# Turning W_tok with 32x32 blocks and VectorE instead of TensorE, and beginning the second half of a fused kernel inside its first half

## The chip, the cores and the metric

The kernel runs on one core of a Trainium2 chip. The metric is the device time of one execution in microseconds. Engine names are those of the profile: PE is TensorE (matmul), PEld its weight load, DVE VectorE, ACT ScalarE, POOL GpSimd, SP the engine that only issues most of the DMAs here.

## What is computed

Three blocks in a row on inputs of batch 4, 8 heads, 768 tokens, head size 48 (so 384 channels):

```
attention:  state = f * state + k v^T ;  y = q state            (gated, token by token, per head)
mix 1:      u = x + (x^T U V)^T ;  x2 = u + relu(u w_ch1) w_ch2
mix 2:      theta = x2 w_theta ;  zr = x2 cos(theta) ;  zi = x2 sin(theta)
            y[t] = sum_s w_tok_r[t,s] zr[s] + w_tok_i[t,s] zi[s]
            u = x2 + y ;  out = u + relu(u w_ch)
```

All inputs are float32. w_tok_r and w_tok_i, together "W_tok", are 768x768 each. Their sum runs over s, which must lie on the partitions of both operands of a matmul, so both matrices are needed transposed.

## The kernel before

**Two halves.** The first half does attention and mix 1, the second mix 2; between them x2 goes through DRAM (`x2_dram`). Each engine has one program written out by hand as a list of steps that all engines walk through in the same order, and semaphores tie them together. A product of two float32 matrices is made of three passes: both are split into a high part (float32r) and the rest, and helper `three` (L1117 to L1121) issues high x high, high x low, low x high. So nearly all matmuls stand under L1119, L1120 and L1121, whatever the stage, 128x128 weights by 384 columns; their tiles tell the stages apart.

**First half, last batch.** `iteration(B - 1)` gives its order: `UP0` (12 steps `up`, w_ch1 on token half 0, 9 matmuls each), `DN[0]` (9 steps `dn`, w_ch2, 12 matmuls each; three steps make one tile of 128 tokens), `UP1` (12 steps `up` on token half 1) and `DN[1]` (9 steps `dn`). The results of `up` and of a `dn` tile go through three PSUM banks in turn, `ring_m` (banks 0, 1, 4): PE waits for the bank that DVE emptied three fills before. For `up` ACT takes the high part (`hh`, L712) and DVE the low one (`hl`, L952); for a `dn` tile DVE adds it to `u_tile` (L957) and ACT issues the store of x2 (L716).

**Preparing mix 2.** A step of the list `W_MIX` is ("w", matrix, k, half): PE transposes three 128x128 squares of `tok_raw` into a PSUM bank (L1282), ACT writes the high part to `wth` (L724) and DVE the low part to `wtl` (L965), both out of that bank. There are 24 such steps. For a token tile k of a batch, step X is PE's transposition of `xa` (L1303) with `xth` (L753) and `xtl` (L985); H is the product with w_theta, 9 matmuls, with five DVE instructions behind it that fold the angle (L993 to L1006); S is ACT's |angle| and two sines (L735 to L741) and POOL's two products `zf` (L638); Z is ACT's `zh` (L746) and POOL's `zl` (L648). Step ("M", k, m) is 6 matmuls: W_tok times z of tile k into output tile m, over the six banks `mixed`; 36 of them make a batch.

`FRONT_UNDER` (12 steps of w_tok_r, X0 to X2, H0, H1, S0) is spread between the steps of `DN[1]`. `FRONT` (12 steps of w_tok_i, S1, H2, Z0, Z1, S2) comes behind the first half. `second(last)` then gives each batch: for tile k the six M steps, with X, H, S of tile k+3 and Z of tile k+2 in between.

**Waits at the border.** The loads of `tok_raw`, whole matrices, and of `theta_raw` wait on SP for the last attention output (`pe_y`) and for step `TAIL[-1]` of the last batch (L519). POOL's first `zf` waits for the end of the first half (`pe_m`), its first `zl` for the last W transposition (`pe_w`). PE waits ahead of `FRONT` for the last `dn` tile, and behind it for all 24 low parts. These waits stand where tiles of the second half lie on memory of the first.

Of the kernel before, what the change touches and what calls it, by code (L numbers as in the profile page):

```python
# [219 lines left out]
def program(nc, q, k, v, f_logit, U, V, w_ch1, w_ch2, w_theta, w_tok_r, w_tok_i, w_ch, out):  # L220
# [4 lines left out]
    with ctx:  # L225
# [83 lines left out]
        with two:  # L309
            wth, wtl = [], []  # L310
            for n in range(2):
                wth.append(sb(f"wth{n}", [P, C, S], F32R, two))
                wtl.append(sb(f"wtl{n}", [P, C, S], F32R, two))
# [1125 lines left out]
```

## Time and profile before

| | |
|---|---|
| median of 3 executions | 756.02 us (753.25 to 757.35) |
| the profiled execution | 755.32 us, of which the span shown by the profile is 753.6 us |
| PE busy | 696.0 us, 92% |
| DVE busy | 432.2 us, 57% |
| ACT busy | 287.0 us, 38% |
| POOL busy | 123.0 us, 16% |
| chain that ended last | PE 61%, SPq 16%, DVE 13%, ACT 5% |

The page is read from the top: who is busy, then the chain that ended last, then the stretches in which the busiest engine is not busy or its clock is down. A matmul's duration on the page overlaps that of the next, so pace is read from the starts.

### The profile page before, as it was taken

The numbers are of one execution on the slowest core, as the hardware profiler recorded it, in microseconds if no ns is written. First come the engines' busy times: TensorE is split into PE (matmuls) and PEld (weight loads), VectorE is DVE, ScalarE is ACT, GpSimd is POOL, SyncE is SP. The second block draws the span as 40 slices with busy tenths as digits, with TensorE's granted clock in tenths as the row PEclk, the third lists the DMA queues.
The fourth block names the chain that finished last, engine by engine and source line by source line (L and its number), as shares of the span: only waits on it lengthen the run. The fifth ranks groups of instructions, "written<-read, shape, count | busy, mean of one in ns | idle before, by whom it ended". The sixth has DMA issues, their size and how long they took to land.

```text
span 753.6 us, 13451 instructions
## 1 busy us (share of the span) xinstructions
PE 696.0 (92%) x5418; PEld 665.7 (88%) x5418; DVE 432.2 (57%) x854; ACT 287.0 (38%) x464; POOL 123.0 (16%) x120
## 2 busy tenths in 40 slices
PE   4886977988999999999999999989999999999998
PEld 3663966877999999999989999979999999999998
DVE  5976574882657885666862413564455455456324
ACT  5772353450453551454531302363232332233211
POOL 1008600000000000000000000026442442443330
PEclk9996898998999999999999999998999999999999
DMA  9897345444502544405100360031004004003101
GB/s 136 147 218 237 46 48 87 76 48 64 84 16 42 85 65 58 71 4 89 26 2 22 132 246 10 12 117 41 22 21 137 21 11 155 24 12 96 32 1 63
DMA packets 182735, 53.20 MB, mean 71 GB/s; under 512 B 163760, under 2 KB 180656, under 8 KB 182672
## 3 DMA queue, kind: packets, MB, share of 16 engines
q1 hardware_dynamic: 179216, 47.62, 31.2%
q10 hardware_dynamic: 3456, 4.72, 1.7%
q8 instruction: 43, 0.70, 0.4%
q14 instruction: 20, 0.16, 0.1%
HBM read 42.86 MB, written 9.44 MB: 69 GB/s over the span
## 4 chain that ended last, share of the span: by engine, by line
PE 61%; SPq 16%; DVE 13%; ACT 5%; issue 3%; DMA 1%; ACTq 0%; DVEq 0%
PE bank L1119 17%; PE bank L1121 17%; PE bank L1120 17%; SPq L448 13%; PE bank L1303 2%; PE bank L1163 2%; DVE decay L858 2%; DVE hl L952 1%; SPq L488 1%; DVE kd L868 1%; PE bank L1193 1%; ACT L671 1%; PE bank L1187 1%; DVE qd L879 1%; DVE qd L884 1%
## 5 line engine op out<-in xcount | busy, mean ns | idle before, releaser
L638 POOL TENSOR_TENSOR zf<-xa,sincos 128x384 f32<-128x384 f32 x48 | 49.2, 1045 | 522.7 <-PE bank L1121 411.0
L1119 PE MATMUL bank<-uth,w1h 128*128 128x384 f32 x288 | 99.1, 344 | 4.0 <-DVE hl L952 2.8
L1119 PE MATMUL bank<-zh,wth 128*128 128x384 f32 x288 | 100.5, 349 | 0.0
L1119 PE MATMUL bank<-w2h,hh 128*128 128x384 f32 x288 | 99.4, 345 | 0.0
L1120 PE MATMUL bank<-zl,wth 128*128 128x384 f32 x288 | 97.5, 338 | 0.0
L1121 PE MATMUL bank<-zh,wtl 128*128 128x384 f32 x288 | 97.5, 338 | 0.0
L1120 PE MATMUL bank<-utl,w1h 128*128 128x384 f32 x288 | 96.9, 337 | 0.0
L1121 PE MATMUL bank<-uth,w1l 128*128 128x384 f32 x288 | 96.9, 337 | 0.0
L1121 PE MATMUL bank<-w2h,hl 128*128 128x384 f32 x288 | 96.5, 335 | 0.0
L1120 PE MATMUL bank<-w2l,hh 128*128 128x384 f32 x288 | 96.4, 335 | 0.0
L712 ACT ACTIVATE hh<-bank 128x384 fp32r<-128x384 f32 x96 | 46.7, 488 | 114.2 <-PE bank L1121 114.2
L952 DVE SCALAR_TENSOR_TENSOR hl<-bank,hh 128x384 fp32r<-128x384 f32 x96 | 52.4, 550 | 59.4 <-ACT hh L712 59.4
L1119 PEld LDWEIGHTS bank<-uth,w1h 128*128 128x128 f32 x288 | 54.5, 189 | 5.8 <-DVE hl L952 3.7
L1120 PEld LDWEIGHTS bank<-zl,wth 128*128 128x128 f32 x288 | 55.1, 191 | 0.0
L1119 PEld LDWEIGHTS bank<-w2h,hh 128*128 128x128 f32 x288 | 54.1, 188 | 1.1 <-issue 0.9
L1119 PEld LDWEIGHTS bank<-zh,wth 128*128 128x128 f32 x288 | 55.0, 191 | 0.0
L1121 PEld LDWEIGHTS bank<-zh,wtl 128*128 128x128 f32 x288 | 54.9, 191 | 0.0
L1120 PEld LDWEIGHTS bank<-utl,w1h 128*128 128x128 f32 x288 | 54.6, 190 | 0.0
L1121 PEld LDWEIGHTS bank<-uth,w1l 128*128 128x128 f32 x288 | 54.5, 189 | 0.0
L1120 PEld LDWEIGHTS bank<-w2l,hh 128*128 128x128 f32 x288 | 54.2, 188 | 0.0
L1121 PEld LDWEIGHTS bank<-w2h,hl 128*128 128x128 f32 x288 | 54.1, 188 | 0.0
L648 POOL TENSOR_TENSOR zl<-zf,zh 128x768 fp32r<-128x768 f32 x24 | 44.1, 1840 | 22.9 <-ACT zh L746 21.0
(140 smaller groups left out, 1280.5 us busy)
## 6 DMA issues: line engine op xcount, KB each, us to landing
v_in<-in_v_dram SPq DMA_DIRECT2D x24, 192.0 KB, 3.7
w_raw<-in_moe_w_ch_dram SPq DMA_DIRECT2D x6, 768.0 KB, 15.5
x_spill<-u_tile ACTq DMA_DIRECT2D x24, 192.0 KB, 2.2
xa<-x_spill SPq DMA_DIRECT2D x24, 192.0 KB, 3.7
xr<-x_spill SPq DMA_DIRECT2D x24, 192.0 KB, 3.3
out_dram<-out_t SPq DMA_DIRECT2D x24, 192.0 KB, 2.1
gate_raw<-in_f_logit_dram SPq DMA_DIRECT2D x3, 1152.0 KB, 9.5
f_blk<-in_f_logit_dram SPq DMA_DIRECT2D x72, 32.0 KB, 2.2
```

The source lines that it names most:

```text
L448: sp.dma_start(dst[32 * i:32 * i + 32, p, 8 * half:8 * half + 8, 0:wide], rows.rearrange("(j r) d -> r j d", r=32)).then_inc(loaded[half], 16)
L488: sp.dma_start(w2_raw[:, ks, :], w_ch2.rearrange("(k p) n -> p k n", p=P)[:, ks, :]).then_inc(s_w2[n], 16)
L638: ins = pool.tensor_tensor(zf[:, k % 2, i, :], xa[:, k % C, :], sincos[k % 2][:, i, :], ALU.mult)
L648: pool.tensor_tensor(zl[:, k % C, :, :], zf[:, k % 2, :, :], zh[:, k % C, :, :].bitcast(FP32), ALU.subtract).then_inc(pool_zl, 1)
L712: act.activation(hh[:, step[2], :], ring_m[n % MB][:, 0:TT], ACT.Relu).then_inc(act_hi, 1)
L858: ins = dve.tensor_tensor_scan(g, g, cap[:, :], 1.0, ALU.mult, ALU.min)
L952: dve.scalar_tensor_tensor(hl[:, f, :], got[:, 0:TT], 0.0, hh[:, f, :].bitcast(FP32), ALU.max, ALU.subtract).then_inc(dve_m, 1)
L1119: pe.matmul(out_ap, wh, xh, start=start, stop=False)
L1120: pe.matmul(out_ap, wh, xl, start=False, stop=False)
L1121: return pe.matmul(out_ap, wl, xh, start=False, stop=stop)
L1163: ins = pe.matmul(to[j][:, p * P:(p + 1) * P], kd[rows, slot, p, :], qd[rows, slot, p, :], start=True, stop=True)
L1303: ins = pe.transpose(to[:, kk * P:(kk + 1) * P], src[:, kk * P:(kk + 1) * P], ident[:, :])
```

## The change

- SP loads each W_tok matrix with 24 DMAs instead of one. Each writes 32 partitions, and its 768 pieces are 32 floats long: a 32x32 block of the matrix goes to the place of its mirror block. w_tok_r no longer waits for `TAIL[-1]`; `theta_raw` and w_tok_i behind it do. The loads of `xa` wait for the end of `UP1` (`UPS_DONE`).
- DVE transposes every 32x32 block in place, 128x768 per instruction (step `wt`, 12 of them); ACT then writes the high part out of SBUF (step `wh`, 128x768) and DVE the low part (same step). PE's 24 W steps are gone, and with them the waits on `pe_w`.
- A list `W_UNDER` (th, 6 wt of w_tok_r, 6 wh of w_tok_r, 6 wt of w_tok_i) is spread over `DN[0] + UP1`. `FRONT_AT` puts X0 to X2, H0 to H2, S0, S1, Z0 and wh(1,0) between the steps of `DN[1]`; `FRONT` is empty. The other five wh of w_tok_i, Z1, S2 and the split of w_ch go into `second` of the first batch.
- The memory map of the second half is another: `wth`, `zh`, `zl` are in two pieces, so that the early pieces lie on memory that is free by then. POOL's first `zf` waits for `UPS_DONE`.
- The waits of PE ahead of and behind `FRONT` are gone. In their place M(0, m) of the first batch waits for its bank where that is one of `ring_m`, and each M(k, 0) of the first batch for the low part of w_tok_i, column k. `mixed` begins with banks 5, 6, 7.

```diff
+W_UNDER = [("th", 0)]
+W_UNDER += [("wt", 0, k) for k in range(C)] + [("wh", 0, k) for k in range(C)] + [("wt", 1, k) for k in range(C)]
+
+FRONT_AT = [[], [("X", 0)], [("X", 1)], [("H", 0), ("wh", 1, 0)], [("H", 1), ("S", 0)], [("X", 2)], [("Z", 0), ("S", 1)],
+            [("H", 2)], []]
+FRONT_UNDER = [s for steps in FRONT_AT for s in steps]
+FRONT = []
...
-        under = spread(DN[1][:-2], FRONT_UNDER, cost) + DN[1][-2:]
-        return [(0, s) for s in UP0 + DN[0] + UP1 + under]
+        under = [x for n, s in enumerate(DN[1]) for x in [s] + FRONT_AT[n]]
+        return [(0, s) for s in UP0 + spread(DN[0] + UP1, W_UNDER, PE_NS) + under]
...
+            if begins and k == 0:
+                out += ahead("X") + [("wh", 1, 1), ("Z", 1), ("S", 2)] + mix[0:4] + ahead("H") + [("wh", 1, 2)]
+                out += mix[4:5] + ahead("Z", k + AHEAD - 1) + ahead("S") + mix[5:6]
+                continue
             out += ahead("X") + ahead("Z", k + AHEAD - 1) + mix[0:3] + ahead("H")
+            if begins:
+
+                out += [("wh", 1, k + 2)] if k + 2 < C else [("ch", 0)]
...
-            sp.wait_ge(dve_r, r_done(B - 1, TAIL[-1]))
-            sp.dma_start(tok_raw[0][:, :, :], w_tok_r.rearrange("(k p) n -> p k n", p=P)).then_inc(s_tok[0], 16)
-            sp.dma_start(tok_raw[1][:, :, :], w_tok_i.rearrange("(k p) n -> p k n", p=P)).then_inc(s_tok[1], 16)
-            sp.dma_start(theta_raw[:, :, :], w_theta.rearrange("(k p) n -> p k n", p=P)).then_inc(s_theta, 16)
+            for n, src in enumerate((w_tok_r, w_tok_i)):
+                for kk in range(C):
+                    for i in range(4):
+                        cols = slice(kk * P + 32 * i, kk * P + 32 * i + 32)
+                        sp.dma_start(tok_raw[n][32 * i:32 * i + 32, kk, :].rearrange("r (j c) -> r j c", c=32),
+                                     src[:, cols].rearrange("(j r) c -> r j c", r=32)).then_inc(s_tok[n], 16)
+                if n == 0:
+                    sp.wait_ge(dve_r, r_done(B - 1, TAIL[-1]))
+                    sp.dma_start(theta_raw[:, :, :], w_theta.rearrange("(k p) n -> p k n", p=P)
+                                 ).then_inc(s_theta, 16)
...
+            sp.wait_ge(pe_m, UPS_DONE)
             for kk in range(C):
                 sp.wait_ge(s_x2[kk], 16)
                 load_x2(0, kk)
...
                 if isinstance(b, int) and b == 0 and k == 0:
-                    pool.wait_ge(pe_m, NM * B)
+                    pool.wait_ge(pe_m, UPS_DONE)
...
-                if isinstance(b, int) and b == 0 and k == 0:
-                    pool.wait_ge(pe_w, len(W_INDEX))
+                if b == 0 and k == EARLY:
+                    pool.wait_ge(pe_m, NM * B)
...
+                elif step[0] == "wh":
+                    _, w, k = step
+                    if (w, k) == (1, 1):
+                        act.wait_ge(pe_m, NM * B)
+                    act.wait_ge(dve_wt, C * w + k + 1)
+                    act.activation(wth(w, k), tok_raw[w][:, k, :], ACT.Copy).then_inc(act_tw, 1)
...
+                kind, w, k = step
+                if kind == "wt":
+                    dve.wait_ge(s_tok[w], 16 * 4 * C)
+                    dve.transpose(tok_raw[w][:, k, :], tok_raw[w][:, k, :]).then_inc(dve_wt, 1)
+                else:
+                    dve.wait_ge(act_tw, C * w + k + 1)
+                    dve.tensor_tensor(wtl[w][:, k, :], tok_raw[w][:, k, :], wth(w, k).bitcast(FP32), ALU.subtract
+                                      ).then_inc(dve_w, 1)
...
+                        if b == 0:
+                            pe.wait_ge(dve_w, C + k + 1)
+                    if b == 0 and k == 0 and mixed[m] in ring_m:
+                        pe.wait_ge(dve_m, NM * B + M_FREE)
...
-            pe.wait_ge(dve_m, NM * B + M_FREE)
-
             for step in FRONT:
                 second_pe(0, step, 0)
-            pe.wait_ge(dve_w, len(W_INDEX))
             for b in range(B - 1):
-                for step in second(False):
+                for step in second(False, b == 0):
                     second_pe(b, step, 1)
```

**PE's order at the border.** This is the kernel before, from the last three matmuls of the last `dn` step on: 12 W transpositions, H2 (one of its three weight tiles is shown), 24 W transpositions, X3 and the first matmuls of M(0, 0).

```order
L1119 MATMUL bank<-w2h,hh 128x384
L1120 MATMUL bank<-w2l,hh 128x384
L1121 MATMUL bank<-w2h,hl 128x384
L1282 MATMUL bank<-ident,tok_raw 128x128 x12
L1119 MATMUL bank<-thh,xth 128x384
L1120 MATMUL bank<-thl,xth 128x384
L1121 MATMUL bank<-thh,xtl 128x384
...
L1282 MATMUL bank<-ident,tok_raw 128x128 x24
L1303 MATMUL bank<-ident,xa 128x128 x3
L1119 MATMUL bank<-zh,wth 128x384
```

And this is the kernel after, from the same three matmuls on.

```order
L1155 MATMUL bank<-w2h,hh 128x384
L1156 MATMUL bank<-w2l,hh 128x384
L1157 MATMUL bank<-w2h,hl 128x384
L1326 MATMUL bank<-ident,xa 128x128 x3
L1155 MATMUL bank<-zh_early,wth 128x384
L1156 MATMUL bank<-zl_early,wth 128x384
L1157 MATMUL bank<-zh_early,wtl 128x384
L1155 MATMUL bank<-zh_early,wth_first 128x384
```

Between the last `dn` matmul and the first M matmul only X3 is left; H2 moved ahead, and the W transpositions are no longer on PE.

**DVE's order under DN[0] and UP1.** Before, three `u_tile` additions and twelve `hl` follow each other, and the W work begins behind them, under `DN[1]`:

```order
L952 SCALAR_TENSOR_TENSOR hl<-bank,hh 128x384 x7
L957 TENSOR_TENSOR u_tile<-bank,u_tile 128x384 x3
L952 SCALAR_TENSOR_TENSOR hl<-bank,hh 128x384 x12
L965 TENSOR_TENSOR wtl<-bank,wth 128x384
L969 TENSOR_TENSOR thl<-theta_raw,thh 128x1152
```

After, the W work stands among them (`thl`, then transpositions and low parts of w_tok_r; the first of the six transpositions of w_tok_i comes behind the sixth `hl` of `UP1`):

```order
L994 TENSOR_TENSOR thl<-theta_raw,thh 128x1152
L1005 STREAM_TRANSPOSE tok_raw<-tok_raw 128x768
L988 TENSOR_TENSOR u_tile<-bank,u_tile 128x384
L1005 STREAM_TRANSPOSE tok_raw<-tok_raw 128x768 x3
...
L983 SCALAR_TENSOR_TENSOR hl<-bank,hh 128x384
L1008 TENSOR_TENSOR wtl<-tok_raw,wth 128x768
L983 SCALAR_TENSOR_TENSOR hl<-bank,hh 128x384 x2
L1005 STREAM_TRANSPOSE tok_raw<-tok_raw 128x768
```

What moved: every `hl` that PE's ring of three banks waits for now has a W instruction ahead of or behind it, and the first `wt` of either matrix carries DVE's wait for its 24 loads.

## Rows read from the trace of the kernel before

**Rows 1.** The page, first part: busy time of each engine.

```profile
PE 696.0 (92%) x5418; PEld 665.7 (88%) x5418; DVE 432.2 (57%) x854; ACT 287.0 (38%) x464; POOL 123.0 (16%) x120
```

**Rows 2.** Windows: stretch, busy PE, PEld, DVE, ACT, POOL, granted clock, DMA share, GB/s.

```profile
460.00:470.00 10.00, 10.00 (x60) 10.00 (x59) 3.34 (x6) 3.33 (x7) 0.00 (x0) 1.00 0.00 0
505.00:510.00 5.00, 1.35 (x10) 0.72 (x7) 4.91 (x10) 4.79 (x11) 3.17 (x3) 0.97 0.98 350
510.00:515.00 5.00, 4.51 (x15) 4.51 (x16) 2.66 (x3) 1.85 (x3) 4.97 (x4) 0.50 0.00 2
```

**Rows 3.** Timeline of PE around the border: start, duration, instruction, idle before.

```profile
472.54 0.34 PE L1119 MATMUL bank<-w2h,hh 128*128 128x384 f32 x1
...
474.63 1.15 PE L1282 MATMUL bank<-ident,tok_raw 128*128 128x128 f32 x9
...
499.29 0.34 PE L1121 MATMUL bank<-w2h,hl 128*128 128x384 f32 x1
500.28 1.53 PE L1282 MATMUL bank<-ident,tok_raw 128*128 128x128 f32 x12 [0.65 <-DVE u_tile L957]
...
507.25 1.01 PE L1282 MATMUL bank<-ident,tok_raw 128*128 128x128 f32 x6 [1.91 <-DVE wtl L965]
...
511.05 0.67 PE L1119 MATMUL bank<-zh,wth 128*128 128x384 f32 x1
...
516.76 0.34 PE L1119 MATMUL bank<-thh,xth 128*128 128x384 f32 x1
...
521.47 0.49 PE L1303 MATMUL bank<-ident,xa 128*128 128x128 f32 x3
```

**Rows 4.** Groups of DVE by shape: count, busy us, mean ns, idle before.

```profile
L952 DVE SCALAR_TENSOR_TENSOR hl<-bank,hh 128x384 fp32r<-128x384 f32 x96 | 52.4, 550 | 59.4 <-ACT hh L712 59.4
L879 DVE STREAM_TRANSPOSE qd<-q_blk 128x512 f32<-128x512 f32 x18 | 12.7, 705 | 0.3
L1103 DVE TENSOR_TENSOR chl<-ch_raw,chh 128x1152 fp32r<-128x1152 f32 x1 | 1.8, 1751 | 1.0 <-ACT chh L806 1.0
L969 DVE TENSOR_TENSOR thl<-theta_raw,thh 128x1152 fp32r<-128x1152 f32 x1 | 1.4, 1358 | 0.5 <-ACT thh L728 0.5
```

**Rows 5.** Groups of ACT and POOL by shape, same columns.

```profile
L746 ACT ACTIVATE zh<-zf 128x768 fp32r<-128x768 f32 x24 | 20.4, 848 | 32.3 <-POOL zf L638 32.1
```

```profile
L638 POOL TENSOR_TENSOR zf<-xa,sincos 128x384 f32<-128x384 f32 x48 | 49.2, 1045 | 522.7 <-PE bank L1121 411.0
L648 POOL TENSOR_TENSOR zl<-zf,zh 128x768 fp32r<-128x768 f32 x24 | 44.1, 1840 | 22.9 <-ACT zh L746 21.0
```

**Rows 6.** Timeline of PE: the last attention output of the last batch.

```profile
392.07 0.42 PE L1193 MATMUL bank<-v_in,scores 128*64 128x48 f32 x8
```

**Rows 7.** SP's queue: one wait in total, times, longest; then two rows of its timeline.

```profile
SPq L519 <- DVE utl L940: 62.3, 1, 62.3
```

```profile
425.69 0.37 SPq L520 DMA_DIRECT2D tok_raw<-in_moe_w_tok_r_dram  x1
426.69 2.40 SPq L522 DMA_DIRECT2D theta_raw<-in_moe_w_theta_dram  x1
```

**Rows 8.** DMA queue q1: packets, MB, share of 16 engines; from 259.2 to 267.6 and from 2 to 12 us.

```profile
q1 hardware_dynamic: 4184, 0.38, 37.3%
```

```profile
q1 hardware_dynamic: 8979, 1.70, 136.6%
```

**Rows 9.** Loads of xa (L528): us from issue to landing.

```profile
DMA to landing us min/median/max: 2.3/3.7/14.7
```

**Rows 10.** Timelines of DVE and ACT: the angle behind H0, the sines of S0.

```profile
485.33 0.56 DVE L993 TENSOR_SCALAR turn<-bank 128x384 f32<-128x384 f32 x1 [1.69 <-PE bank L1121]
...
487.92 0.36 DVE L1006 TENSOR_SCALAR angle<-angle 128x384 f32<-128x384 f32 x1
```

```profile
495.90 0.53 ACT L735 ACTIVATE fold<-angle 128x384 f32<-128x384 f32 x1
...
498.18 0.60 ACT L741 ACTIVATE sincos<-fold,halfpi 128x384 f32<-128x384 f32 x1
```

More of the change, by code:

```diff
@@ L185, in later, with second @@
     return not isinstance(batch, int) or batch > 0
-def second(last):
+def second(last, begins=False):
     out = []
@@ L309, in program @@
         with two:
[L310 to L313, printed above, removed]
+            xa = sb("xa", [P, C, DM], FP32, two)
+            xth = sb("xth", [P, NXS, KD, P], F32R, two)
+            xtl = sb("xtl", [P, NXS, KD, P], F32R, two)
+            turn = sb("turn", [P, DM], FP32, two)
+            angle = sb("angle", [P, NXS, DM], FP32, two)
+            fold = sb("fold", [P, DM], FP32, two)
@@ L317, in program @@
                 tok_raw = [sb(f"tok_raw{n}", [P, C, S], FP32, raw) for n in range(2)]
+            wtl = [sb(f"wtl{n}", [P, C, S], F32R, two) for n in range(2)]
+            wth0 = sb("wth0", [P, C, S], F32R, two)
+            thh = sb("thh", [P, KD, DM], F32R, two)
+            with ExitStack() as raw:
                 theta_raw = sb("theta_raw", [P, KD, DM], FP32, raw)
-            zh = sb("zh", [P, C, 2, DM], F32R, two)
-            zl = sb("zl", [P, C, 2, DM], F32R, two)
-            turn = sb("turn", [P, DM], FP32, two)
@@ L332, in program @@
-            xth = sb("xth", [P, NXS, KD, P], F32R, two)
-            xtl = sb("xtl", [P, NXS, KD, P], F32R, two)
-            ch_raw = sb("ch_raw", [P, KD, DM], FP32, two)
-            sincos.append(sb("sincos1", [P, 2, DM], FP32, two))
-            zf = sb("zf", [P, NXS, 2, DM], FP32, two)
+            thl = sb("thl", [P, KD, DM], F32R, two)
+            gap = sb("gap", [P, DM], FP32, two)
+            xr = sb("xr", [P, C, DM], FP32, two)
+            with ExitStack() as raw:
+                ch_raw = sb("ch_raw", [P, KD, DM], FP32, raw)
@@ L1101, in _ @@
                 second_dve(0, step, 0)
-            dve.wait_ge(act_ch, 1)
-            dve.tensor_tensor(chl[:, :, :], ch_raw[:, :, :], chh[:, :, :].bitcast(FP32), ALU.subtract
-                              ).then_inc(dve_ch, 1)
             for b in range(B - 1):
-                for step in second(False):
+                for step in second(False, b == 0):
                     second_dve(b, step, 1)
@@ L1271, in mix_mlp @@
                 ins.then_inc(pe_m, 1)
-            def w_transposed(step):
-                _, w, k, half = step
-                n = W_INDEX[step]
-                if k == 0 and half == 0:
-                    pe.wait_ge(s_tok[w], 16)
-                before = [m for s, m in W_INDEX.items() if m < n and w_bank(s) == w_bank(step)]
-                if before:
-                    pe.wait_ge(dve_w, before[-1] + 1)
-                for i in range(TI):
-                    ins = pe.transpose(bank[w_bank(step)][:, i * P:(i + 1) * P],
-                                       tok_raw[w][:, TI * half + i, k * P:(k + 1) * P], ident[:, :])
-                ins.then_inc(pe_w, 1)
             def second_pe(b, step, phase):
@@ L1403, in _ @@
                     mix_mlp(B - 1, step)
-            pe.wait_ge(dve_m, NM * B + M_FREE)
             for step in FRONT:
                 second_pe(0, step, 0)
-            pe.wait_ge(dve_w, len(W_INDEX))
             for b in range(B - 1):
-                for step in second(False):
+                for step in second(False, b == 0):
                     second_pe(b, step, 1)
```

93 lines of the change are left out of this document (45 added, 48 removed).

## The prediction, made before the changed kernel ran

> **What bounds the kernel now.** I read the page first: PE is busy for 92% of the span [rows 1], so time comes from fewer PE instructions, from PE's gaps or from its clock. Then the windows around the border of the halves. In the last batch (460 to 470 us) PE is full at clock 1.00, while DVE and ACT work a third of the time: there is room for them, none on PE. Behind the first half the picture turns: from 505 to 510 us PE is busy 1.35 of 5 us and DVE and ACT nearly all the time; from 510 to 515 us PE works again but with granted clock 0.50, the lower of its two levels (1.2 instead of 2.4 GHz), right behind those idle us [rows 2]. The timeline of PE gives the marks: DN[1] starts at 472.54 us, its last matmul at 499.29, M(0,0) at 511.05, H3 at 516.76, X4 at 521.47; the named waits are for `wtl`, the W chain through PSUM [rows 3].
>
> **The sum on PE.** The stretch from 472.54 to 521.47, 48.93 us, holds the same products in both kernels: 108 matmuls of DN[1], 36 of H0 to H3, 36 of M(0,*), and X0 to X3 with 3 transpositions each; before, 72 W transpositions too. The pace at full clock is 0.174 us (12 matmuls from 472.54 to 474.63). A transposition: nine in 1.15 us, less the tail of the last, about 0.17 (0.34 long at a pace of 0.17), over nine: 0.11 us [rows 3].
> - after: 180 x 0.174 + 12 x 0.11 = 31.3 + 1.3 = 32.6 us;
> - so 48.9 - 32.6 = 16.3 us can go. Its parts: 72 x 0.11 = 7.9 us of W transpositions; the 18 matmuls from 511.05 to 516.76 took 5.71 us instead of 3.13, so 2.6 us of low clock; the remaining 5.8 us are PE's gaps between 499.5 and 511.
>
> I take off 0.5 us of it for the first X and small gaps at the new order's joints (X0 is nearly late, below): 15.8 us. From X4 on the order is as before and PE is full, so the rest of the span stays. If the idle stretch goes, I see nothing left ahead of M(0,0) to drop the clock.
>
> **What hides the work that was moved.** *Transpositions on DVE.* 12 of 128x768. The trace has 128x512 at 705 ns [rows 4]; by width 1.06 us, at least 0.7. Low parts from SBUF: 1358 ns for 1152 columns gives 0.91 for 768. UP1 lasts 12 x 9 x 0.174 = 18.8 us. DVE has there 12 `hl` of 0.55, six `wt` and three `wh`: 6.6 + 6.4 + 2.7 = 15.7 us. It fits, and one `hl` late by 1 us is covered: with three banks PE comes back two fills (3.1 us) after an `up` ends, and ACT and DVE need about 1.1 us for it. In DN[0] DVE has only three additions. ACT's high part (848 ns, [rows 5]) goes the same way. Cost on the path: 0; without that cover 1 us per `wt`.
>
> *Loads.* SP has been waiting since 425.7 - 62.3 = 363.4 us [rows 7]; attention's last output starts at 392.07 [rows 6], so w_tok_r is issued from about 392.5. A matrix is 24 x 768 = 18,432 packets of 128 bytes. Two rows give their price [rows 8]: 4184 block packets (64 and 128 bytes) held 16 engines for 37.3% of 8.4 us, that is 0.75 ns per packet if the queue were full, and 8979 packets of 192 bytes passed in 10 us, 1.11 ns each. So 14 to 20.5 us per matrix; I take 20, the saturated row. w_tok_r is there by about 415; DVE asks for it behind DN[0]'s second step, near 438. w_tok_i is issued from 426 (behind theta) and is there by about 448. DVE asks for it behind the sixth `hl` of UP1: 472.54 - 18.8 = 453.7, plus 6 x 1.57, plus 1.1, 464 us. Cover 16 us, and 3 more until PE's ring runs dry.
>
> The Trainium skill speaks against these loads: "DMA: Bandwidth & Descriptors", section "Specifications", puts the least transfer for line rate at 512 bytes and says that below it the engine reads, modifies and writes. The trace agrees that small packets are slow (1.70 MB in 10 us with 192-byte ones, [rows 8]), and the sum would be the same by the page, as long as the loads land under the cover; if they don't, it is rival C.
>
> *xa.* Its six loads waited for nothing near; now they are issued only when UP1 ends, t0 = 472.5. X0 stands behind two `dn` steps, t0 + 4.2; landing takes 2.3 to 14.7, median 3.7 us [rows 9]. At the median X0 waits for nothing, with 0.3 us to spare; the first of six should be among the quick ones. Longest case: 10.7 us.
>
> *The chain that M(0,0) hangs on.* PE reaches H0's end at t0 + 10.7 (48 `dn` matmuls, X0, X1, H0) and M(0,0) at t0 + 24.8. The angle takes 485.33 to 488.28, 3.0 us, the sines with their table load 495.90 to 498.78, 2.9 us [rows 10]; POOL's two `zf` 2.1, `zh` 0.85, `zl` 1.84 [rows 5]. The sum is 10.7 us, and ACT must also do dn5's store and `xth` in between, which wait for DVE (about 1 us): `zl` of tile 0 is ready at t0 + 22. Slack some 3 us. For tile 1 the same walk gives `zl` at t0 + 31 for a wait at t0 + 33.
>
> **The rivals.**
> *A, the forecast: all gaps close.* 755.3 - 15.8 = 739.5 us. The profiled time is 0.7 under the median of the three runs, so the same sum on the median gives 740.2; I keep 739.5, as either is inside the spread. For it: PE full under DN[1] already, and each cover above is larger than its bound. 737 to 742.
>
> *B, the border still waits.* X0 waits for its load, or POOL and DVE slow each other and M(0,0) or M(1,0) waits for `zl`. The row that speaks for it: `chl`, beside POOL's `zf`, took 1751 ns where `thl` of the same shape, with POOL idle, took 1358 [rows 4]. The low parts of w_tok_i are new work of that kind in the first tiles. If POOL's first `zf` and `zl` took twice as long, 3.9 us against a slack of 3, one to two us are lost: 741.5. If xa landed as in the longest row, 10.7 us: 750. So 742 to 750.
> [...]
>
> *D, no measurable gain.* The work moves and another wait takes its place, for 12.5 to 20 us. That needs a stall of DVE as in C, but shorter: w_tok_i landing between about 478 and 486.
>
> *C, slower than before.* Place: DVE's wait for w_tok_i in UP1. With it DVE's later `hl` are blocked, so PE stops at the tenth `up` (453.7 + 9 x 1.57 = 467.8). Price: if each of the 24 DMAs held SP as long as `theta_raw` did, 2.40 us [rows 7], the last lands at 426.7 + 57.6 + 2 = 486, and with one `wt` and one `hl` PE goes on at 487.9: 20 us lost, 759.5 us. It decides from a landing at 482 on, that is 3.0 ns per packet, against 0.75 to 1.11 in the rows. Against it: `theta_raw` was issued 1 us behind two whole matrices, so its 2.40 us are the wait for a full queue, which ends as fast as packets pass. For it: the pieces come from matrix rows 32 apart, a pattern that none of the rows shows.
>
> **How the numbers follow.** Chances: A 0.74, B 0.15, D 0.04, C 0.07. The predicted time is A's, 739.5 us. A alone spans 737 to 742; up to 748, most of B is taken in, which makes about 0.8. A difference of 0.5%, 3.8 us, is what a measurement of this kernel can tell from none: faster by more (below 752.2) in A and B, 0.89; within it D, 0.04; slower C, 0.07.
>
> **What the profile would show.** No 128x128 transposition of `tok_raw` on PE and 12 STREAM_TRANSPOSE of 128x768 near 1.06 us. The `tok_raw` DMAs of w_tok_i landing ahead of 464 us, about 20 us behind their issue. No idle of PE in UP1. DN[1] still starting near 472.5; M(0,0) near 497.5, X4 near 505.5, clock 1.00 throughout. Waits of PE for `xa` (X0) and for `zl` under 1 us together. Wrong would be the sum if DN[1] started late (C or D), if the clock fell all the same, or if tiles 3 to 5 of the first batch waited for low parts of w_tok_i.

## The result and the profile after

| | median | executions | ratio to before |
|---|---|---|---|
| before, same chip | 754.71 us | 753.25 to 757.35 (4) | |
| after | 742.47 us | 741.30 to 743.97 (4) | 0.984 (0.982 to 0.986) |
| after, again on another chip | 743.50 us, before 755.46 | 742.95 to 746.21 (5) | 0.985 (0.983 to 0.988) |

The change makes the kernel 12.2 us faster. The forecast was a gain of 15.8 us, to 739.5 us in all. The profiled execution took 741.3 us, its span 739.6.

The page of the kernel after, busy time of each engine; it answers to [rows 1]. PE lost 72 transpositions and 10.8 us of busy time, and DVE gained 10.4 us:

```profile
PE 685.2 (93%) x5346; PEld 656.3 (89%) x5346; DVE 442.6 (60%) x854; ACT 286.3 (39%) x452; POOL 121.9 (16%) x120
```

The timeline of PE, kernel after, as in [rows 3]: start of DN[1], X0, the last `dn` matmul, X3, M(0,0), X4, the last matmul ahead of H4, H4, the fifteenth and sixteenth matmul from there, and X5.

```profile
470.97 0.33 PE L1155 MATMUL bank<-w2h,hh 128*128 128x384 f32 x1
...
475.14 0.49 PE L1326 MATMUL bank<-ident,xa 128*128 128x128 f32 x3
...
495.24 0.34 PE L1157 MATMUL bank<-w2h,hl 128*128 128x384 f32 x1
495.42 0.49 PE L1326 MATMUL bank<-ident,xa 128*128 128x128 f32 x3
495.66 0.42 PE L1155 MATMUL bank<-zh_early,wth 128*128 128x384 f32 x1
...
503.56 0.49 PE L1326 MATMUL bank<-ident,xa 128*128 128x128 f32 x3
...
506.87 0.34 PE L1157 MATMUL bank<-zh_early,wtl 128*128 128x384 f32 x1
509.40 0.45 PE L1155 MATMUL bank<-thh,xth 128*128 128x384 f32 x1 [2.19 <-DVE xtl L1024]
...
513.46 0.38 PE L1157 MATMUL bank<-zh_early,wtl 128*128 128x384 f32 x1
513.68 0.33 PE L1155 MATMUL bank<-zh_early,wth 128*128 128x384 f32 x1
...
515.76 0.49 PE L1326 MATMUL bank<-ident,xa 128*128 128x128 f32 x3
```

DN[1] began 1.57 us earlier than in the trace of before, though PE has the same work up to it; in a second trace of the same code it began at 472.70. So the border is measured from the start of DN[1]:

| from the start of DN[1] to | before | after | gain |
|---|---|---|---|
| M(0,0) | 38.5 us | 24.7 us | 13.8 us |
| X4 | 48.9 us | 32.6 us | 16.3 us |
| X5 | 57.1 us | 44.8 us | 12.3 us |
| end of the span | 281.1 us | 268.6 us | 12.5 us |

The 16.3 us of the forecast are there at X4. One tile later 4.0 are gone again, and nothing changes behind that. The next matmul was due at 506.87 + 0.17 = 507.04 and started at 509.40, 2.36 us late, and then 15 matmuls took 4.28 us (509.40 to 513.68) instead of 15 x 0.174 = 2.61: 1.67 us more.

X5 of before, in PE's timeline of that kernel:

```profile
529.60 0.49 PE L1303 MATMUL bank<-ident,xa 128*128 128x128 f32 x3
```

Windows of the kernel after, columns as in [rows 2]. DVE's load under UP1 (460 to 470) rose from 3.34 to 7.71 us with PE still full. The clock was 1.00 up to 510 us and, where [rows 2] had 0.50 for 5 us, fell to 0.53 and 0.61 for some 4 us:

```profile
460.00:470.00 10.00, 10.00 (x60) 10.00 (x59) 7.71 (x11) 3.35 (x7) 0.00 (x0) 1.00 0.00 0
500.00:510.00 10.00, 7.80 (x46) 7.45 (x45) 6.19 (x7) 4.40 (x8) 6.92 (x6) 1.00 0.67 235
...
510.00:512.00 2.00, 2.00 (x9) 2.00 (x8) 0.00 (x0) 1.46 (x2) 0.99 (x2) 0.53 0.18 44
512.00:514.00 2.00, 2.00 (x9) 2.00 (x8) 1.83 (x3) 0.12 (x1) 1.34 (x1) 0.61 0.15 55
514.00:516.00 2.00, 2.00 (x15) 1.97 (x14) 1.86 (x4) 0.61 (x2) 0.00 (x0) 1.00 0.00 0
```

**What H4 waited for.** PE waits ahead of H4 for `xtl` (L1024), the low part of X4. Three timelines of the kernel after show the chain back from there: DVE, ACT, POOL.

```profile
501.67 0.56 DVE L1032 TENSOR_SCALAR turn<-bank 128x384 f32<-128x384 f32 x1 [2.06 <-PE bank L1157]
502.26 1.21 DVE L1035 TENSOR_SCALAR turn<-turn 128x384 f32<-128x384 f32 x1
...
504.76 1.88 DVE L1045 TENSOR_SCALAR angle<-angle 128x384 f32<-128x384 f32 x1
506.57 0.95 DVE L1008 TENSOR_TENSOR wtl<-tok_raw,wth_rest 128x768 fp32r<-128x768 f32 x1
508.79 0.56 DVE L1024 TENSOR_TENSOR xtl<-bank,xth 128x384 fp32r<-128x384 f32 x1 [1.28 <-ACT xth L786]
```

```profile
506.74 0.53 ACT L768 ACTIVATE fold<-angle 128x384 f32<-128x384 f32 x1 [2.60 <-DVE angle L1045]
507.36 0.52 ACT L772 ACTIVATE sincos<-angle 128x384 f32<-128x384 f32 x1
507.78 0.60 ACT L774 ACTIVATE sincos<-fold,halfpi 128x384 f32<-128x384 f32 x1
508.29 0.47 ACT L786 ACTIVATE xth<-bank 128x384 fp32r<-128x384 f32 x1
```

```profile
501.27 1.99 POOL L667 TENSOR_TENSOR zf<-xa,sincos 128x384 f32<-128x384 f32 x2
504.22 2.21 POOL L677 TENSOR_TENSOR zl_early<-zf,zh_early 128x768 fp32r<-128x768 f32 x1 [0.96 <-ACT zh_early L779]
```

X4 is in PSUM at 504.05 (503.56 + 0.49), but its high part `xth` stands on ACT behind S3, the sines of tile 3, and S3 waits for the angle of tile 3 on DVE. That angle is late for two reasons that the rows show. H3 stands behind four M steps in this first tile, not three as elsewhere, so its chain begins one step, 1.04 us, later. And L1045, which takes 0.36 us in all but two of the 24 tiles, took 1.88 and ended 0.2 us behind POOL's `zl` of tile 2 (504.22 + 2.21 = 506.43). L1035 (1.21 us) ended likewise behind `zf`, but that is not new: the same instruction (L996 there) took between 0.36 and 1.69 us in the kernel before, with the same mean of 893 ns as after. DVE's groups of the kernel before:

```profile
L996 DVE TENSOR_SCALAR turn<-turn 128x384 f32<-128x384 f32 x24 | 21.4, 893 | 0.8
L1006 DVE TENSOR_SCALAR angle<-angle 128x384 f32<-128x384 f32 x24 | 9.3, 388 | 0.8
```

The Trainium skill ("SBUF — State Buffer", section "Who interferes with whom") says that a `tensor_scalar` can enter a mode, where its operands meet the conditions of that mode, in which DVE contends with GpSimd for a port pair that the two share, and that whoever issues first holds the pair for its whole instruction. The two rows agree with that: L1045 started 0.5 us behind `zl`, and L1035 while `zf` was running, and both ended 0.2 us behind it.

**Covers that held.** SP's queue of the kernel after, then two rows of DVE:

```profile
390.94 18.32 SPq L545 DMA_DIRECT2D tok_raw<-in_moe_w_tok_r_dram  x24
...
424.48 17.93 SPq L545 DMA_DIRECT2D tok_raw<-in_moe_w_tok_i_dram  x24
471.17 2.73 SPq L556 DMA_DIRECT2D xa<-x_spill  x6
```

```profile
L1005 DVE STREAM_TRANSPOSE tok_raw<-tok_raw 128x768 f32<-128x768 f32 x12 | 11.3, 961 | 0.0
L1008 DVE TENSOR_TENSOR wtl<-tok_raw,wth 128x768 fp32r<-128x768 f32 x6 | 5.6, 948 | 1.4 <-ACT wth L761 1.3
```

The transpositions (L1005) have 0.0 us of idle before them: no load was late. The first one of w_tok_i began at 462.8. These loads took this long to land, from the issue:

```profile
DMA to landing us min/median/max: 2.4/3.6/5.3
```

The last was issued at 441.7, so it was there by 447.0. PE's named waits of the whole stretch from 392 us on are two, and the longer is the one described:

```profile
PE bank L1155 <- DVE xtl L1024: 2.2, 1, 2.2
PE bank L1326 <- DVE xr L1018: 0.2, 1, 0.2
```

### The profile page after: what moved, and what is told of

It is laid out like the page before. It is cut to its first block, busy times and chain, and to the rows that moved or that the text cites. A ratio compares the mean times of both kernels' runs of the same rounds, so it can differ in the third digit from the quotient of the medians.

```text
span 739.6 us, 13346 instructions
## 1 busy us (share of the span) xinstructions
PE 685.2 (93%) x5346; PEld 656.3 (89%) x5346; DVE 442.6 (60%) x854; ACT 286.3 (39%) x452; POOL 121.9 (16%) x120
## 4 chain that ended last, share of the span: by engine, by line
PE 58%; SPq 22%; DVE 11%; ACT 4%; issue 3%; DMA 1%; ACTq 0%; DVEq 0%
SPq L470 19%; PE bank L1155 17%; PE bank L1157 17%; PE bank L1156 17%; PE bank L1326 2%; SPq L510 2%; DVE decay L889 1%; PE bank L1199 1%; DVE hl L983 1%; PE bank L1223 1%; PE bank L1229 1%; DMA v_in<-in_v_dram 1%; DVE scores L932 1%; DVE kd L899 1%; PE bank L1271 1%
## 5 line engine op out<-in xcount | busy, mean ns | idle before, releaser
L1157 PE MATMUL bank<-zh_early,wtl 128*128 128x384 f32 x144 | 48.4, 336 | 0.0
L1157 PE MATMUL bank<-zh_late,wtl 128*128 128x384 f32 x144 | 48.3, 335 | 0.0
L1032 DVE TENSOR_SCALAR turn<-bank 128x384 f32<-128x384 f32 x24 | 13.4, 557 | 55.0 <-PE bank L1157 55.0
L768 ACT ACTIVATE fold<-angle 128x384 f32<-128x384 f32 x24 | 12.6, 524 | 75.9 <-DVE angle L1045 75.9
L1229 PE MATMUL bank<-v_in,scores 128*64 128x48 f32 x768 | 38.3, 229 | 2.7 <-DMA v_in<-in_v_dram 2.7
L1223 PE MATMUL bank<-state,qd 128*64 128x96 f32 x320 | 31.2, 274 | 9.8 <-DMA v_in<-in_v_dram 9.4
L1199 PE MATMUL bank<-qd,kd 64*128 64x128 f32 x384 | 29.8, 297 | 10.8 <-DVE kd L916 7.1
```

Of the source, the lines that this page charges most:

```text
L1157: return pe.matmul(out_ap, wl, xh, start=False, stop=stop)
L1199: ins = pe.matmul(to[j][:, p * P:(p + 1) * P], kd[rows, slot, p, :], qd[rows, slot, p, :], start=True, stop=True)
L1223: pe.matmul(bank_y[toks, 2 * D * p:2 * D * (p + 1)], qd[:, slot, p, toks], state[:, p, :], start=True, stop=False)
L1229: ins = pe.matmul(bank_y[toks, D * h:D * (h + 1)], scores[:, j, p, toks], v_in[:, c % 3, h, :], start=(c == 0), stop=(c == 0 or j == 1))
```

## The experiments

Theory T1: the border gained what was worked out, and 4 us were lost again by one chain (H3's place, POOL holding L1045, S3 ahead of X4's high part), 2.4 us as a wait and 1.7 us as low clock behind it. Rival T2: the missing 3.6 us are spread over the second half (more DVE work, other banks), or lie in the first. All kernels are the kernel after with the edit shown. Where the code ahead of DN[1] is unchanged, DN[1] begins between 471 and 474.6 us, so the runs are also compared by the time from the start of DN[1] to the end of the span, 268.6 us in the kernel after.

### One link of the chain at a time

**h3early**: H3 behind three M steps, as in the other tiles.

```diff
-                out += ahead("X") + [("wh", 1, 1), ("Z", 1), ("S", 2)] + mix[0:4] + ahead("H") + [("wh", 1, 2)]
-                out += mix[4:5] + ahead("Z", k + AHEAD - 1) + ahead("S") + mix[5:6]
+                out += ahead("X") + [("wh", 1, 1), ("Z", 1), ("S", 2)] + mix[0:3] + ahead("H") + [("wh", 1, 2)]
+                out += mix[3:5] + ahead("Z", k + AHEAD - 1) + ahead("S") + mix[5:6]
```

> The changed kernel with H3 put behind the third M step of tile 0 instead of the fourth. Theory: the 2.4 us that PE stood ahead of H4 (506.9 to 509.4 us) are one chain, H3, the five angle instructions on DVE (slowed by POOL), S3 on ACT, and behind it on ACT the high part of X4; and the low clock behind it, 15 matmuls in 4.3 instead of 2.6 us, comes from that stall. With H3 1.04 us earlier its first SBUF-only instruction starts ahead of POOL's zf of tile 2 and is not held: angle ready near 503.5, xtl of X4 near 506.2, ahead of the 507.0 at which PE wants it. So no stall, no low clock, span 735.6 us, that is 4 us less. Rival 1, that the low part of w_tok_i column 2, which stands ahead of xtl on DVE, is what is late: 1 us less only, stall 1.3 us. Rival 2, that xa of tile 4 or POOL alone sets it: nothing changes.

Measured: 741.0 us (738.78 to 742.79), ratio 0.981 (0.979 to 0.983). The wait ahead of H4 is gone, the clock stays at 1.00, and X5 comes at +41.0 us from the start of DN[1] instead of +44.8. One tile later a small one appears. PE's timeline of h3early, H5:

```profile
519.49 0.45 PE L1155 MATMUL bank<-thh,xth 128*128 128x384 f32 x1 [0.37 <-DVE xtl L1024]
```

With H3 1.04 us earlier L1035 of tile 3 takes 0.36 us and L1045 1.06, so this one move also takes away most of what POOL held. From DN[1] to the end: 266.6 us, 2.0 us less, where 4 were expected. X5 to X7 took 17.4 us instead of 16.3, and X7 to T0 (the first transposition of a finished tile `xr`) 11.3 instead of 10.6: that is where the other 1.8 us went. What changed there is L1035 again, which now runs beside POOL's `zl`: 1.91, 1.66 and 1.66 us in tiles 4 to 6, where the kernel after has 0.86, 0.55 and 0.96. DVE's timeline of h3early, tile 4:

```profile
513.17 1.91 DVE L1035 TENSOR_SCALAR turn<-turn 128x384 f32<-128x384 f32 x1
```

**x4first**: S3 moved behind X4, so that `xth` comes ahead of the sines on ACT.

```diff
-                out += mix[4:5] + ahead("Z", k + AHEAD - 1) + ahead("S") + mix[5:6]
+                out += mix[4:5] + ahead("Z", k + AHEAD - 1) + mix[5:6]
                 continue
-            out += ahead("X") + ahead("Z", k + AHEAD - 1) + mix[0:3] + ahead("H")
+            out += ahead("X") + [("S", 3)] * (begins and k == 1)
+            out += ahead("Z", k + AHEAD - 1) + mix[0:3] + ahead("H")
```

> The changed kernel with S3 (the sines of tile 3) behind X4 on every engine, the rest as it was. Theory (chain H3, angle, S3, X4's high part): X4's high part is made at 504.2 us at once, but DVE makes its low part behind the angle of tile 3 (506.6) and the low part of w_tok_i column 2 (507.5): xtl at 508.1, H4 at 508.1, stall 1.1 us instead of 2.4, so 1.3 us less, and up to 3 us less if the clock stays up. If ACT's order had no part in it: stall 2.4 us as before.

Measured: 742.19 us (741.62 to 743.21), ratio 0.984 (0.982 to 0.985). The wait ahead of H4 fell from 2.19 to 0.83 us, another of 0.51 us came one tile later, X5 came at +41.9 us, and DN[1] to the end took 267.5 us. The move takes away 1.4 of the 2.2 us; the rest stays, since `xtl` still stands on DVE behind the late angle (L1045 took 1.88 us again).

**zl2late**: only POOL is touched; its `zl` of tile 2 waits until DVE has done the angle of tile 3.

```diff
+                if b == 0 and k == 2:
+                    pool.wait_ge(dve_ang, 4)
```

> The changed kernel with one wait more: POOL's zl of tile 2 waits until DVE has finished the angle of tile 3. Only who works beside whom changes. Theory that POOL holds DVE's SBUF-only tensor_scalar up: L1045 of tile 3 takes 0.36 us instead of 1.88, the angle is ready near 505.1 us, xtl of X4 near 507.7, stall 0.7 us instead of 2.4; L1035 of tile 3 stays at 1.2 us, as it stands beside zf. If the 1.88 us had another cause: no change of it, and stall 2.4 us.

Measured: 741.34 us (741.14 to 741.77), ratio 0.983 (0.981 to 0.984). DVE's timeline of zl2late, the angle of tile 3, and PE's, H4:

```profile
504.19 1.21 DVE L1037 TENSOR_SCALAR turn<-turn 128x384 f32<-128x384 f32 x1
...
506.69 0.36 DVE L1047 TENSOR_SCALAR angle<-angle 128x384 f32<-128x384 f32 x1
```

```profile
509.81 0.45 PE L1157 MATMUL bank<-thh,xth 128*128 128x384 f32 x1 [0.68 <-DVE xtl L1026]
```

With POOL's `zl` out of the way the instruction takes 0.36 us instead of 1.88, and the wait shrinks by just that, 2.19 - 1.52 = 0.67. The other one, still beside `zf`, takes 1.21 as before. So it is shown that POOL's instruction stretches DVE's. After a wait of 0.68 us the clock stayed at 1.00, and X5 comes at +41.7 us. From DN[1] to the end: 266.6 us, as in h3early.

**allthree**: H3 early, and wh(1,2) and S3 behind X4.

```diff
-                out += ahead("X") + [("wh", 1, 1), ("Z", 1), ("S", 2)] + mix[0:4] + ahead("H") + [("wh", 1, 2)]
-                out += mix[4:5] + ahead("Z", k + AHEAD - 1) + ahead("S") + mix[5:6]
+                out += ahead("X") + [("wh", 1, 1), ("Z", 1), ("S", 2)] + mix[0:3] + ahead("H")
+                out += mix[3:5] + ahead("Z", k + AHEAD - 1) + mix[5:6]
                 continue
-            out += ahead("X") + ahead("Z", k + AHEAD - 1) + mix[0:3] + ahead("H")
+            out += ahead("X") + [("wh", 1, 2), ("S", 3)] * (begins and k == 1)
+            out += ahead("Z", k + AHEAD - 1) + mix[0:3] + ahead("H")
```

> The changed kernel with H3 behind the third M step, S3 behind X4, and the split of w_tok_i column 2 behind X4 too. Theory: no stall of PE from the border to the end of batch 0, granted clock 1.00 throughout, span 735.6 us, time about 4 us under the changed kernel, near 738 us. If the clock fell for another reason than the stall: a stretch with clock near 0.5 stays and the gain is 2.4 us.

Measured: 742.17 us (738.88 to 742.67), ratio 0.982 (0.980 to 0.984), DN[1] to the end 266.4 us. X5 comes at +40.75 us: 44.8 - 40.75 is the whole 4.0 us. But the same chain now bites one tile later, as DVE's and PE's timelines of allthree show:

```profile
514.61 1.88 DVE L1046 TENSOR_SCALAR angle<-angle 128x384 f32<-128x384 f32 x1
```

```profile
519.26 0.44 PE L1156 MATMUL bank<-thh,xth 128*128 128x384 f32 x1 [0.35 <-DVE xtl L1025]
```

All four speak for T1 and against T2: each of the three links, changed alone, leaves a wait of 0.83 us or less ahead of H4, no low clock follows, and X5 comes 2.9 to 3.8 us earlier. So the links don't add up; one of them is enough for most of the loss. They also show that a good part of the 4 us is only passed on. In h3early, x4first, zl2late and allthree alike X6 to X7 takes 8.5 to 8.6 us, where the kernel after needs 8.1 and PE is full: in h3early the first matmuls of H6 and H7 start some 0.3 us late, with L1035 at 1.7 us. No run tests that by itself, but whfirst below has L1035 at 0.36 us in all these tiles and 8.1 us from X to X.

### What the parts of the change are worth

**after_again**: the kernel after, unchanged, beside the next three.

> The changed kernel once more, for a tight interval. 742 to 743 us; M(0,0) 24.7 us behind the start of DN[1]; the stall ahead of H4 again, 2.2 to 2.4 us, with the low clock behind it.

Measured: 743.5 us (742.95 to 746.21), before 755.46. M(0,0) at +24.7 us, the wait ahead of H4 2.20, X5 at +44.8: the loss belongs to the order and comes in every trace of it.

**no_early**: H2, S1 and Z0 back behind the first half, with PE's and POOL's waits for its end; H1 and S0 stand two and three `dn` steps later. Block loads and DVE's transpositions stay.

```diff
-FRONT_AT = [[], [("X", 0)], [("X", 1)], [("H", 0), ("wh", 1, 0)], [("H", 1), ("S", 0)], [("X", 2)], [("Z", 0), ("S", 1)],
-            [("H", 2)], []]
+FRONT_AT = [[], [("X", 0)], [("X", 1)], [("H", 0), ("wh", 1, 0)], [], [("X", 2)], [("H", 1)], [("S", 0)], []]
-FRONT = []
+FRONT = [("S", 1), ("H", 2), ("Z", 0)]
...
-                    pool.wait_ge(pe_m, UPS_DONE)
+                    pool.wait_ge(pe_m, NM * B)
...
+            pe.wait_ge(dve_m, NM * B + M_FREE)
```

> The changed kernel with the early begin taken back: H2, S1 and Z0 behind the first half, PE waiting there for the last dn tile and POOL's first zf for the end of the first half, as in the kernel before; loads and DVE transpositions stay. The gain of the changed kernel at the border is 12.3 us, of which 7.9 are PE's transpositions. Theory: behind the last dn matmul come the wait for u_tile (1 us), H2, then POOL's zf (2.1), zh (0.85), zl (1.84) from the end of the first half on: M(0,0) about 5.5 us behind the last dn matmul instead of 0.4, less H2's 1.6 us of work, so 3.5 us of idle and some 2.5 us of low clock: 6 us slower than the changed kernel, if the stall at H4 goes or stays the same. If the transpositions alone carried the gain: within 2 us of it.

Measured: 748.45 us (748.14 to 749.29), ratio 0.991 (0.989 to 0.993). The gap is back. PE's timeline of no_early at M(0,0), and the window behind it:

```profile
502.52 0.66 PE L1154 MATMUL bank<-zh_early,wth 128*128 128x384 f32 x1 [4.14 <-issue]
```

```profile
505.00:510.00 5.00, 5.00 (x21) 5.00 (x20) 0.15 (x1) 0.96 (x2) 3.79 (x3) 0.63 0.73 254
```

So of the 12.2 us, 7.0 come from W_tok leaving PE (755.46 - 748.45; the forecast had 72 x 0.11 = 7.9 for the instructions) and 5.0 from the early begin (748.45 - 743.5, same chip). Both are what is left at the end. At X4, from the start of DN[1], the two parts are 8.2 us each (48.9 before, 40.8 in no_early, 32.6 after): in no_early PE waits only 0.19 us ahead of H4, so of the 4 us that the kernel after loses there the early begin bears nearly all.

**wi_thrice**: w_tok_i is loaded three times over, each pass behind the one before; rival C made to happen.

```diff
-                for kk in range(C):
+                for turn_no, kk in [(x, y) for x in range(3 if n else 1) for y in range(C)]:
+                    if turn_no and kk == 0:
+                        sp.wait_ge(s_tok[n], 16 * 4 * C * turn_no)
...
-                    dve.wait_ge(s_tok[w], 16 * 4 * C)
+                    dve.wait_ge(s_tok[w], 16 * 4 * C * (3 if w else 1))
```

> The changed kernel with w_tok_i loaded three times, one after the other, so that its last piece lands about 3 x 20 us behind 424.5, near 485 us, instead of near 444. By the prediction's rival C: DVE stands at its first w_tok_i transposition from about 463 us, PE at the tenth up of UP1, 467 us, and goes on at about landing + 1.6: 19 to 20 us of stall, time 760 us. The load of xa comes later too (SP's queue), landing + 3 us, hidden behind the delayed UP1. If the cover were larger than worked out (DVE's wait not reaching PE): under 10 us.

Measured: 764.67 us (one execution). DVE's and PE's timelines of wi_thrice:

```profile
485.95 0.98 DVE L1007 STREAM_TRANSPOSE tok_raw<-tok_raw 128x768 f32<-128x768 f32 x1 [21.53 <-DMA tok_raw<-in_moe_w_tok_i_dram]
```

```profile
487.43 0.69 PE L1157 MATMUL bank<-uth,w1h 128*128 128x384 f32 x1 [19.45 <-DVE hl L985]
```

A load that ends at 485.9 stops PE for 19.45 us in UP1, as rival C had it for 486 (20 us). Some 2 us of low clock came on top (granted clock 0.50 from 486 to 492 us), which rival C's price lacked. Its place and price are shown; in the kernel after the load ends 16 us ahead of its use, and C does not happen.

**wt_thrice**: every 32x32 transposition done three times.

```diff
-                    act.wait_ge(dve_wt, C * w + k + 1)
+                    act.wait_ge(dve_wt, 3 * (C * w + k + 1))
...
-                    dve.transpose(tok_raw[w][:, k, :], tok_raw[w][:, k, :]).then_inc(dve_wt, 1)
+                    for n in range(3):
+                        if n:
+                            dve.wait_ge(dve_wt, 3 * (C * w + k) + n)
+                        dve.transpose(tok_raw[w][:, k, :], tok_raw[w][:, k, :]).then_inc(dve_wt, 1)
```

> The changed kernel with every 32x32 transposition of W_tok done three times (the result is the same): 24 instructions of 0.96 us more on DVE, half of them under DN[0] and half under UP1. Under UP1 DVE then has 12 hl, 18 transpositions and 3 low parts: 6.6 + 17.4 + 2.9 = 26.9 us against PE's 18.8. Cover of the change itself was 18.8 - 15.7 = 3.1 us. Theory: PE falls behind by 5 to 9 us. If the banks of PSUM decoupled the two completely: under 1 us.

Measured: 750.86 us (one execution), 7.4 more than the kernel after beside it. PE's waits in wt_thrice for the low parts of `up`, in all and longest:

```profile
PE bank L1158 <- DVE hl L983: 6.2, 4, 1.7
```

A fifth wait, for `u_tile` in DN[0], is 1.3 us long; together they are 7.5 us, the whole difference. Two more transpositions ahead of an `hl` (1.9 us) are more than the ring of three banks covers; one, as in the kernel after, costs nothing.

This trace shows one thing more. The wait ahead of H4 is there again, as long as in the kernel after, but the clock stays at 1.00 behind it, and X5 comes at +43.4 us instead of +44.8:

```profile
519.05 0.44 PE L1158 MATMUL bank<-thh,xth 128*128 128x384 f32 x1 [2.20 <-DVE xtl L1027]
```

So a wait of 2.2 us is not always followed by low clock. And these 1.4 us did not reach the end either: DN[1] to the end is 268.6 us, as in the kernel after.

### Trying to keep the 4 us

**xfirst**: H3 behind three M steps; in the first batch S of the tile before directly behind X, and the high and low part of w_tok_i behind it, later than in the kernel after.

```diff
-                out += ahead("X") + [("wh", 1, 1), ("Z", 1), ("S", 2)] + mix[0:4] + ahead("H") + [("wh", 1, 2)]
-                out += mix[4:5] + ahead("Z", k + AHEAD - 1) + ahead("S") + mix[5:6]
+                out += ahead("X") + [("wh", 1, 1), ("Z", 1), ("S", 2)] + mix[0:3] + ahead("H")
+                out += mix[3:5] + ahead("Z", k + AHEAD - 1) + mix[5:6]
+                continue
+            if begins:
+                out += ahead("X") + [("S", k + 2)] + ahead("Z", k + AHEAD - 1) + [("wh", 1, k + 1)] + mix[0:3]
+                out += ahead("H") + [("ch", 0)] * (k == C - 2) + mix[3:5] + ahead("S") * (k == C - 2) + mix[5:6]
+                continue
             out += ahead("X") + ahead("Z", k + AHEAD - 1) + mix[0:3] + ahead("H")
-            if begins:
-
-                out += [("wh", 1, k + 2)] if k + 2 < C else [("ch", 0)]
```

> The order cured for every tile of the first batch: H3 behind the third M step, the sines S and the split of w_tok_i behind the next X on all engines, so that X's high and low parts no longer stand behind the sines. The run with the three moves at tile 3 to 4 alone lost no time ahead of H4, but PE stood 0.35 us each ahead of the next H steps for xtl. Theory (each H waits for a chain angle, sines, X's high part): no stall and clock 1.00 up to the end of batch 0's M steps; X7 at 57.0 us behind the start of DN[1] (61.1 in the changed kernel, 58.1 with the three moves), span from there to the end 264.5 to 265.5 us (268.6, 266.4). If the extra stalls are POOL's and DVE's alone and the order has no part: 266.4 as before.

Measured: 747.31 us (745.87 to 749.78), ratio 0.990 (0.988 to 0.992): slower than the kernel after by 4.8 us, and my expectation of 3 to 4 us less failed. PE's waits in xfirst, the last two rows of ACT ahead of a low part, and that part on DVE:

```profile
PE bank L1156 <- DVE wtl L1009: 5.5, 4, 2.0
PE bank L1327 <- DVE xr L1019: 1.8, 1, 1.8
```

```profile
519.12 0.85 ACT L780 ACTIVATE zh_late<-zf 128x768 fp32r<-128x768 f32 x1 [2.19 <-POOL zf L668]
519.88 0.83 ACT L762 ACTIVATE wth_rest<-tok_raw 128x768 fp32r<-128x768 f32 x1
```

```profile
520.74 1.95 DVE L1009 TENSOR_TENSOR wtl<-tok_raw,wth_rest 128x768 fp32r<-128x768 f32 x1 [5.08 <-ACT wth_rest L762]
```

`wth_rest` now stands on ACT behind `zh`, which waits for POOL, which waits for S; and its low part falls beside POOL's `zl` and takes 1.95 us instead of 0.95.

**nolock**: the inputs of L1035 and L1045 are written as 3 x 128 instead of 384, to see whether the form of the access decides that POOL holds them.

```diff
-                    dve.tensor_scalar(turn[:, :], turn[:, :], ROUND, None, ALU.subtract).then_inc(dve_rest, 1)
+                    dve.tensor_scalar(turn[:, :], turn[:, :].rearrange("p (a b) -> p a b", a=3), ROUND, None,
+                                      ALU.subtract).then_inc(dve_rest, 1)
```

(The other line, L1045, likewise.)

> The changed kernel with the two SBUF-only instructions of the angle (L1035, L1045) reading their input as 3 x 128 instead of 384 columns; same values. Theory that they are held up by POOL because they run in a fast mode (0.36 us for 384 columns, where PSUM or two-input forms take 0.56) for which DVE takes a path that POOL uses: if the shape keeps them out of that mode, each takes 0.56 us, and neither is ever held, mean 0.56 instead of 0.89 and 0.45; angle of tile 3 ready 2.0 us earlier, stall ahead of H4 about 0.2 us instead of 2.2, clock stays up, 4 us less. If the shape makes no difference to the machine: durations and time as in the changed kernel.

Measured: 742.37 us (741.81 to 744.50), ratio 0.983 (0.982 to 0.985). Nothing changed: the wait ahead of H4 is 2.2 us again, L1045's instruction takes 1.88 there, and 0.36 where POOL is idle. The way the access is written makes no difference here. Why POOL holds this instruction is so not settled further; that it does was shown by zl2late.

**xfirst_nolock**: the edits of xfirst and nolock together.

> Both of the edits above together. Theory: as the first of them, 264.5 to 265.5 us from the start of DN[1] to the end, since without stalls left the second has nothing to take; if the shape does nothing, the same as the first alone. The best version so far in either case, near 738.5 us against 742.5 of the changed kernel.

Measured: 749.82 us (748.02 to 750.61), ratio 0.993 (0.992 to 0.995), with the same four waits of PE for `wtl`, 5.5 us in all. The order is what costs, with either form of the access.

**whfirst**: as xfirst, but the high part of w_tok_i ahead of S, so that ACT never has it behind `zh`.

```diff
+                out += ahead("X") + [("wh", 1, k + 1), ("S", k + 2)] + ahead("Z", k + AHEAD - 1) + mix[0:3]
+                out += ahead("H") + mix[3:5] + (ahead("S") + [("ch", 0)]) * (k == C - 2) + mix[5:6]
```

> As the version with S behind X for every tile, which lost 8 us to PE's waits for the low part of w_tok_i, but with the split of w_tok_i right behind X, ahead of the sines, so that ACT's high part no longer stands behind zh, which waits for POOL. Theory (what decides is what stands ahead of a step on ACT that PE waits for): X's and w_tok_i's parts are ready at once, PE waits for neither wtl nor xtl in the first batch, clock 1.00; X7 at 57.0 us behind the start of DN[1] (61.1 in the changed kernel), and from that start to the end of the span 265 us (268.6), time 739 us. Rival, that DVE held up by POOL is enough to stall PE in any order: stalls of 0.3 to 1.7 us per tile stay, 267 us or more.

Measured: 744.74 us (741.26 to 746.24), ratio 0.985 (0.982 to 0.988), DN[1] to the end 269.0 us. Up to the end of tile 5 it does all that was wanted: X5 at +40.75, X7 at +57.0 us, no wait, clock 1.00, and L1035's instruction at 0.36 us throughout. Then PE's and DVE's timelines of whfirst:

```profile
545.05 0.55 PE L1327 MATMUL bank<-ident,xr 128*128 128x128 f32 x3 [3.35 <-DVE xr L1019]
```

```profile
543.17 1.36 DVE L1000 TENSOR_TENSOR chl<-ch_raw,chh 128x1152 fp32r<-128x1152 f32 x1 [2.83 <-ACT chh L756]
544.45 1.01 DVE L1019 TENSOR_TENSOR xr<-bank,xr 128x384 f32<-128x384 f32 x2
```

The split of w_ch, which I had put behind S of the last tile, now stands on DVE ahead of the additions that T0 waits for, and waits there for ACT: 3.35 us and low clock behind it give back the 4 us. Splitting w_ch earlier was not tried. No version clearly beats the kernel after; h3early, zl2late and allthree are 2 us shorter from DN[1] on, which their medians do not show clearly.

## Why the prediction was right, and where it was not

- **The sum on PE** held to 0.1 us: M(0,0) at +24.7 us (forecast 24.8), X4 at +32.6 (32.6). The same stretch gained 16.3 us, as worked out.
- **Transpositions and low parts on DVE**: 0.96 us (forecast 1.06) and 0.95 (0.91). No idle of PE in UP1; wt_thrice shows where that cover ends.
- **Loads**: w_tok_i was in place by 447.0 (forecast 448) and wanted at 462.8 (464). Rival C did not happen, and wi_thrice showed its mechanism and price.
- **xa**: X0 at +4.17 us, without a wait (forecast 4.2).
- **The chain to M(0,0)**: `zl` of tile 0 ended at 490.87 + 1.85 = 492.7, that is +21.8 (forecast 22), and that of tile 1 at +30.4 (31). Both are ahead of PE.
- **The step that failed** is "From X4 on the order is as before and PE is full, so the rest of the span stays". The order was not as before: the diff puts four M steps, not three, ahead of H3 in tile 0, and so shifts the angle and the sines of tile 3 toward X4's high part, with POOL's `zl` beside L1045. This cost 2.4 us of wait and 1.7 us of clock. The allowance of 0.5 us for the new joints should have been 4, and "clock 1.00 throughout" was wrong for 4 us.
- **Rival B** foresaw that POOL and DVE slow each other, but for another pair: `zl` slowed by DVE's low parts, with M(0,0) or M(1,0) waiting. What was held was a DVE instruction with one input in SBUF, and H4 waited. The trace of before had such rows: L996 took up to 1.69 us beside POOL. The time, 742.5 us, lies where A ends and B begins; by the place of the loss it was neither.
- **The end**: 12.2 us gained instead of 15.8, inside the range of 737 to 748. The stretch that was added up came out as forecast; the measured time lies past A's upper end of 742, and the part of the range that caught it was there for waits in front of M(0,0) and M(1,0) that did not occur. That share of it is luck.

## What to carry to other kernels

A sum over one engine's instructions tells well what a border can give; the loss then sits in the first place behind it where the order differs by one step, so compare the order there too and walk each chain over all engines up to where the old steady pattern begins. When work is removed from the bounding engine, give every link ahead of it as much slack as it had in the steady pattern, or a gain of 4 us is passed from tile to tile and comes out as 2. In-order engines make a "ready" step wait behind one that isn't: here X4's high part behind S3, `wth_rest` behind `zh`, and `xr` behind the split of w_ch.
